# State sums of the later tiles: stationary pieces of 64 columns at a stride, in place of 32 contiguous ones

**Profile.** One profiled execution on the slowest core, in us unless ns is written; L12 is line 12 of the kernel. 1 busy time (PEld: TensorE's weight loads), 2 busy tenths in 40 slices (PEclk: granted clock), 3 DMA queues, 4 the chain that ended last, 5 costly groups with the idle time before them and its releaser, 6 DMA issues.

```text
span 925.3 us, 22784 instructions
## 1 busy us (share of the span) xinstructions
PE 904.3 (98%) x9915; PEld 744.6 (80%) x9915; DVE 564.8 (61%) x724; ACT 327.2 (35%) x536; POOL 210.1 (23%) x193
## 2 busy tenths in 40 slices
PE   4799999999999999999999999999999999999998
PEld 3688788888888888887888888888888888888886
DVE  7888848656874776487344465555555555555553
ACT  6853633254344425433544521211211211212211
POOL 7654505332350434044214510000000000000000
PEclk8599999999999999999999999999999999999999
DMA  8532072034205312420081020100100100200000
GB/s 275 159 135 98 2 217 83 3 76 143 82 3 138 123 40 60 161 81 2 2 276 66 1 69 0 42 26 0 68 0 0 68 0 0 68 0 0 35 1 34
DMA packets 24965, 61.05 MB, mean 66 GB/s; under 512 B 3216, under 2 KB 11408, under 8 KB 22352
## 3 DMA queue, kind: packets, MB, share of 16 engines
q1 hardware_dynamic: 24672, 59.07, 20.3%
q10 hardware_dynamic: 208, 0.72, 0.2%
HBM read 46.15 MB, written 9.44 MB: 60 GB/s over the span
## 4 chain that ended last, share of the span: by engine, by line
PE 96%; POOL 1%; issue 1%; DMA 1%; ACT 1%; DVE 0%; POOLq 0%; DVEq 0%
PE ph L798 28%; PE ph L746 15%; PE acc L807 14%; PE acc L811 14%; PE acc L808 14%; PE ps L567 4%; PE ps L650 1%; POOL k_t L1354 1%; PE ps L561 1%; DMA q_early<-q 1%; PE ps L554 1%; PE py L650 1%; PE ph L650 0%; PE py L729 0%; POOL k_t L1347 0%
## 5 line engine op out<-in xcount | busy, mean ns | idle before, releaser
L1015 ACT ACTIVATE g_hi<-g 128x512 fp32r<-128x512 f32 x192 | 121.2, 631 | 424.2 <-PE acc L811 335.5
L1274 DVE TENSOR_TENSOR g_lo<-g,g_hi 128x512 fp32r<-128x512 f32 x192 | 142.1, 740 | 193.8 <-ACT g_hi L1015 193.1
L807 PE MATMUL acc<-g_hi,w_lo 128*128 128x512 f32 x576 | 226.3, 393 | 0.0
L798 PE MATMUL ph<-x_hi,w_hi 128*128 128x512 f32 x576 | 224.5, 390 | 0.0
L798 PE MATMUL ph<-x_lo,w_hi 128*128 128x512 f32 x576 | 224.3, 389 | 0.0
L811 PE MATMUL acc<-g_lo,w_hi 128*128 128x512 f32 x576 | 224.3, 389 | 0.0
L808 PE MATMUL acc<-g_hi,w_hi 128*128 128x512 f32 x576 | 224.2, 389 | 0.0
L746 PE MATMUL ph<-x_hi,w_lo 128*128 128x512 f32 (+1 forms) x579 | 165.6, 394 | 0.6 <-DVE w_lo L1249 0.5
L807 PEld LDWEIGHTS acc<-g_hi,w_lo 128*128 128x128 f32 x576 | 108.1, 188 | 23.0
L798 PEld LDWEIGHTS ph<-x_hi,w_hi 128*128 128x128 f32 x576 | 108.1, 188 | 22.9
L798 PEld LDWEIGHTS ph<-x_lo,w_hi 128*128 128x128 f32 x576 | 108.1, 188 | 22.8
(11 more groups left out here) (154 smaller groups left out, 624.6 us busy)
## 6 DMA issues: line engine op xcount, KB each, us to landing
v_t<-v SPq DMA_DIRECT2D x6, 1024.0 KB, 6.4
a_t<-alpha SPq DMA_DIRECT2D x5, 1024.0 KB, 7.3
k_t<-k SPq DMA_DIRECT2D x5, 1024.0 KB, 5.2
x<-x_out SPq DMA_DIRECT2D x6, 768.0 KB, 8.1
x_in<-x SPq DMA_DIRECT2D x6, 768.0 KB, 4.9
kT<-trees SPq DMA_DIRECT2D x64, 64.0 KB, 2.0
q_w<-q SPq DMA_DIRECT2D x10, 384.0 KB, 5.4
out<-prob SPq DMA_DIRECT2D x5, 768.0 KB, 3.8
```

What stands on the lines that cost most here:

```text
L798: mm = pe.matmul(ph[:, f % 2, :], w_hi[:, f, kt * 128:(kt + 1) * 128], x[:, kt, :], start=False, stop=(x is x_lo and kt == KT - 1))
L807: pe.matmul(acc[:, m, :], w_lo[:, f, part], g_hi[:, f % 2, :], start=(f == 0), stop=False)
L1015: act.activation(g_hi[:, f % 2, :], g[:, f % 2, :], ACT.Copy).then_inc(g_hi_made, 1)
L1274: dve.tensor_tensor(g_lo[:, f % 2, :], g[:, f % 2, :], g_hi[:, f % 2, :].bitcast(F32), ALU.subtract).then_inc(g_lo_made, 1)
```

**Old kernel.**

- median of 3 runs: 928.18 us (926.62 to 928.49)
- profiled execution, its own time: 926.99 us
- its span: 925.3 us
- TensorE matmuls busy: 904.3 us, 98% of the span
- VectorE busy: 564.8 us, 61%
- ScalarE, GpSimd busy: 327.2 us, 210.1 us
- share of TensorE in the chain that ended last: 96%
- mean granted TensorE clock: 0.987
- transfers `kT<-trees`: 64, of 64 KB each, 2.0 us from issue to landing (median)

**Reference program.**

```python
state = zeros(B, H, 48, 48)
for t in range(768):
    state = alpha[:, :, t, :, None] * state + einsum('bhd,bhe->bhde', k[:, :, t], v[:, :, t])
    y[:, :, t] = einsum('bhd,bhde->bhe', q[:, :, t], state)
x = y.transpose(0, 2, 1, 3).reshape(3072, 384)
h = x @ w_in1;  x1 = (h - tanh(h)) @ w_out1
h = x1 @ w_in2; out = (maximum(h, 0) + alpha2 * minimum(h, 0)) @ w_out2
```

**Patch.** The columns of the turned keys are laid out feature by feature (16 pairs side by side), not pair by pair (32 features side by side). The transfers stay as they are. The state product then takes all 64 features of a head as one stationary piece, whose columns stand 16 elements (64 bytes) apart, and makes 32 matmuls a tile, not 64. The transposes write their 32 elements at that stride too. The first tile is left as it was.

```diff
+        kT_later = kT[:, :, :].rearrange("p (h half) (f x) -> p h (half f) x", half=2, x=X)
...
-                        for r in range(4):
-                            hh, features = r // 2, min(32, D - 32 * (r % 2))
-                            mm = pe.matmul(ST_BANK[lane][32 * r:32 * r + features, D * at:D * (at + 1)],
-                                           kT[:, r, 32 * x:32 * x + features],
+                        for hh in range(2):
+                            mm = pe.matmul(ST_BANK[lane][64 * hh:64 * hh + 64, D * at:D * (at + 1)],
+                                           kT_later[:, hh, :, x],
                                            v_t[:, VP * x + D * half_of(lane, hh):VP * x + D * (half_of(lane, hh) + 1)],
                                            start=True, stop=True)
...
                         dve.transpose(
-                            k_turned[:, :, 32 * PAIRS * i:32 * PAIRS * (i + 1)].rearrange("p n (x f) -> p x n f", f=32),
+                            k_turned[:, :, :].rearrange("p n (f x) -> p x n f", x=X)[:, PAIRS * i:PAIRS * (i + 1)],
                             k_t[:, PAIRS * C * i:PAIRS * C * (i + 1)].rearrange("p (x n t) -> p x n t", x=PAIRS, n=NB)
```

**After the run.** Slower: a run takes 0.96% more time than it did.

| | before | after |
|---|---|---|
| median | 927.74 us (926.62 to 928.49, 4 runs) | 936.32 us (936.09 to 937.36, 4 runs) |
| span of the profiled execution | 925.3 us | 935.6 us |
| state sum of one later tile | 1.50 us | 3.74 us |
| one transpose of keys | 679 ns | 1031 ns |
| TensorE matmuls, records and busy | 9915, 904.3 us | 9659, 913.7 us |

The kernel became slower by 0.96%: the ratio after to before is 1.0096, 95% interval 1.0078 to 1.0113, about 8.6 us by the medians. Its first changed sum starts 1.05 us later than before. Of that, 1.02 us are there already at the scores that start at 66.44 us before and 67.46 us after, ahead of any changed instruction. With this the spans differ by 10.3 us.

The account below looks back on a forecast made before the run. TensorE, busy 98% of the span, was taken to bound the kernel. With +0.9 us for the four later state sums, transposes hidden and nothing added for the strided load, it predicted 929.1 us, range 926.5 to 935.5.

Parts of the forecast that it names:

- the strided weight load: Later tiles' state sums: if it sets the pace, 49 ns a record, 3.1 us for 64 records, 6.5 us in all.
- the wider pieces: Later tiles' state sums: if spacing follows columns loaded, 64 for 48, 33 ns a record, 2.1 us a tile, +2.4 us in all.
- halving the count of matmuls brings nothing: Later tiles' state sums: a record costs twice as much with half the groups, so +0.3 us over four tiles.
- both bounds: Record spacing in the later tiles' state sums: 24.5 ns gives +0.3 us, 33 ns gives +2.4 us in all.
- a third of the way: The amount taken for the four later state sums, between +0.3 and +2.4 us: about +0.9 us.
- the strongest way to slower: Later tiles' state sums: the strided weight load sets the pace, 1.6 us more a tile, 934.7 us; no chance of its own.
- a factor of 1.5: VectorE's 1824 ns against 1214 ns at 64x1024, applied to the strided weight load (33 x 1.5 = 49 ns) and the transposes.
- the 37% given to all slower outcomes: Whole kernel: chance of being slower by over 0.2%, beside 58% within 0.2% and 5% faster.
- forecast to be hidden: Four transposes, 2.7 us, end 1.4 us later; their transfers land 2.7 us ahead of the sum, so no cost.

**Why the prediction was wrong: the strided weight load is the main case, not the tail.**

The change halved the matmuls of four state sums, gave each 64 columns to load in two column groups of the array, and read those columns 64 bytes apart. The forecast was 929.1 us, most likely within 0.2% of before; measured were 936.3 us, 8.6 us slower. In what follows a piece is what one matmul loads, and a record is one of the two entries that a matmul leaves in the trace; "a record took 31.3 ns" is the distance from one to the next.

**The main cause.** The state sum of a tile went from 1.50 to 3.74 us, four times, 9.0 us in all. It lies between two products of the layer on TensorE, which is busy 98% of the span, so nothing hides it. With the same 64 columns read side by side the sum took 2.00 us and the kernel 928.6 us. So of the 2.24 us a tile 1.74 are the read at 64 bytes and 0.50 the wider pieces in two groups. With the columns 8 bytes apart the sum took 2.06 us, with 16 bytes already 3.97 us.

**Right: halving the count of matmuls brings nothing.** The forecast said so from the first tile's sum, which already loads 48 columns in two groups: 1.57 us for 64 records, as long as 128 records of the smaller pieces. Side by side, a record took 11.7 ns with 24 loaded columns on average in four groups, 24.5 with 48 and 31.3 with 64 in two, about 0.5 ns for each loaded column. Whether the first step comes from the columns or from the halved groups was not separated; the second, at equal groups, is the columns. The moving columns count too: with 48 loaded, 64 moving instead of 48 made it 30.2 ns. The change also loads the 16 columns of zeros that the smaller pieces had left out.

**Wrong in size: the wider pieces.** The forecast had both bounds, 24.5 ns a record if only the groups count and 33 ns if the columns do, and took +0.9 us, a third of the way from +0.3 to +2.4 us. Measured were 31.3 ns, near the upper one: 4 x 0.50 = 2.0 us.

**The step that failed: the stride of the weight read was left out of the sum.** The forecast added nothing for it. It stood apart as the strongest way to slower, 934.7 us, at a factor of 1.5 taken from VectorE, within the 37% given to all slower outcomes. The runs showed 4 x 1.74 = 7.0 us for it. First, it is not a chance case: nothing in the profile spoke for the weight read being free. Second, the factor was too small: 58.4 against 31.3 ns is 1.87 at 64 columns, and 44.7 against 24.5 ns is 1.82 at 48. With 1.87 x 33 ns the forecast would have had 62 ns, about 4 us a tile, near the measured 3.74.

The factor of 1.5 was not the price of a stride on VectorE either. It compared two products of 64x1024 elements, 1824 and 1214 ns, as a strided and a plain form. But the 1824 ns are those of the form that reads one operand side by side, from `q_pairs`. The same line of code with that operand read from `q_w` as well, in separated pairs, took less, in the kernel before:

```profile
L1074 DVE TENSOR_TENSOR q_w<-q_w,a_t 64x1024 f32<-64x1024 f32 x10 | 14.0, 1398 | 0.2
```

So most of what the 1824 ns stand above 1214 is not the price of a stride.

**Why the load shows at all.** With 24 instead of 48 value columns moving, the strided sum still took 3.64 us. So at the stride the load of the pieces is the pace, and the matmul of 48 columns runs beside it. The Trainium skill, "TensorE: Matmul & The Clock Gate", section "LDWEIGHTS (loading the stationary operand)", gives a load P/1.2 ns for P columns, which makes an estimate of 53 ns for 64, and names no stride. No run here shows a load by itself: in the trace one lasts 138 ns side by side and about 205 ns at the stride, and loads overlap, one every 31.3 or 58.4 ns. The measurement decides.

**Transposes: right in size by luck, half right in effect.** The strided transposes took 1031 ns for 679, a factor of 1.52 where 1.5 was forecast, but from the pair of rows that does not show a stride. They were forecast to be hidden, since their transfers land 2.7 us before the sum needs them. In the changed kernel they look hidden: with the packed transposes put back, the strided sum alone took 935.9 us, as slow as both together, though its interval, 1.6 us either way, leaves room for a cost of 1 or 2 us. On the kernel before they are not: the strided transposes alone took 929.5 against 927.2 us, and packed transposes lengthened by repeating two of four took 929.2 against 927.4 us. The first of these has TensorE stopping four times, for 2.0 us together, twice at the scores of a tile's third group.

**What stays open.** The stops are put down to "issue" and stand inside groups of matmuls without a wait; what TensorE lacked in them no view shows. They are not the transposes' alone: with half of the value columns moving and the transposes untouched, the kernel before stopped at the same record for 0.16 us and once more for 0.33 us. Nor does it take a long sum to lose them: with the 64 columns side by side, a sum of 2.00 us and the strided transposes, no scores stopped. Open as well is why the price comes between 8 and 16 bytes: only distances that are powers of two were run. No complete kernel tried is faster than the one before: with pieces of 32 and 16 columns in four groups at the stride it took 929.2 us, with pieces of 48 at the stride 931.1 us.

**What to carry to other kernels.**

Price an operand by its columns and by how far apart they lie. In the rows here, with 48 columns on the other side, a record took about 0.5 ns for each 4-byte column of the wider operand when these lie 4 or 8 bytes apart, and 0.9 to 1.0 ns at 16 or 64 bytes, on the stationary and, at 4 and 64 bytes, on the moving side. Fewer, wider matmuls gained nothing: 64 records of 48 columns took 1.57 us where 128 of 24 on average took 1.50. Zeros that ride along cost like any column: without the 16 of them the strided sum fell from 3.74 to 2.86 us. When a layout change puts a stride on one operand, put its price into the sum as the likely case unless a row of the same engine shows it free; and before a row is taken as the price of a stride, look at what its operands are. A change that is hidden from its own reader can still cost: here transposes that end 1.2 us later cost about 2 us alone, in a place that the forecast had not priced.

**What the runs showed of the hardware that was not expected.**

- The price of the distance is a step between 8 and 16 bytes: sums of 2.00, 2.06, 3.97 and 3.74 us at 4, 8, 16 and 64 bytes. 16 bytes is slightly worse than 64.
- It is the same for the moving operand: 3.75 us with 64 keys moving 64 bytes apart, 1.93 us side by side.
- Small pieces in four column groups pay less of it: 16.7 ns a record at 24 columns on average, against 44.7 ns at 48 in two groups, where twice the four groups' figure would be 33.4 ns. Which of the two does it, width or groups, is not shown.
- VectorE's transpose with 32 elements written 64 bytes apart takes 1031 ns for 128x512 elements, 679 ns with them side by side.
- TensorE can stop for 0.2 to 0.8 us inside a group of matmuls that has no wait, at the same record in several kernels: after 106 of the 128 records of one group it stopped for 0.55 us with strided transposes, for 0.82 us with transposes made twice, and for 0.16 us with half of the value columns moving and the transposes as before.
